# Two products of the attention stage move from VectorE to GpSimd

## The edit

GpSimd makes the product of r and k (`rk`) and the product of the middle weights (`mid_w`), at the head of its work on each pair, ahead of that pair's three masks. The first scan of the next pair waits for the middle weights of this one, since it overwrites their inputs.

```diff
@@ VectorE, mid_up(n)
                 if n:
                     dve.wait_ge(r_ready, n)
-                if n >= 2:
-                    dve.wait_ge(mid_rows_ready, n - 1)
+                    dve.wait_ge(mid_w_ready, n)
                 V.tensor_tensor_scan(decay[:, 0:SCAN], wrk_sb[i][:, 0:SCAN], ones_at[:, :], 0.0, ALU.mult, ALU.add).then_inc(mid_up_ready, 1)
@@ VectorE, products(n)
-                V.tensor_tensor(mid_w[n % 2][:, :], rows[:, NC:2 * NC - 1, WHOLE], rows[:, 1:NC, WHOLE], ALU.mult).then_inc(mid_w_ready, 1)
@@ VectorE, r_inputs(n)
-                if n:
-                    dve.wait_ge(bonus_full, 2 * n - 1)
-                V.tensor_tensor(rk[:, :], r, k, ALU.mult).then_inc(rk_ready, 1)
@@ GpSimd
             for n in range(PAIRS):
+                i = n % 3
+                r, k = wrk_sb[i][:, 2 * SCAN:2 * SCAN + S], wrk_sb[i][:, 2 * SCAN + S:]
+                pool.wait_ge(ld_rk[i], 16 * (n // 3 + 1))
+                if n:
+                    pool.wait_ge(r_ready, n)
+                    pool.wait_ge(bonus_full, 2 * n - 1)
+                nc.gpsimd.tensor_tensor(rk[:, :], r, k, ALU.mult).then_inc(rk_ready, 1)
+                rows = decay[:, :].rearrange("p (g m) -> p g m", m=ROW)
+                pool.wait_ge(mid_up_ready, n + 1)
+                if n >= 2:
+                    pool.wait_ge(mid_rows_ready, n - 1)
+                nc.gpsimd.tensor_tensor(mid_w[n % 2][:, :], rows[:, NC:2 * NC - 1, WHOLE], rows[:, 1:NC, WHOLE], ALU.mult).then_inc(mid_w_ready, 1)
                 for s in range(3):
                     pool.wait_ge(a_copied, 3 * n + s + 1)
```

## The computation

```python
# r, k, v, w: (4, 8, 768, 48), u: (8, 48)
for t in range(S):
    kt, vt, rt, wt = k[:, :, t], v[:, :, t], r[:, :, t], w[:, :, t]
    cur = np.einsum('bhd,bhe->bhde', u[None] * kt, vt)
    y[:, :, t] = np.einsum('bhd,bhde->bhe', rt, state + cur)
    state = wt[:, :, :, None] * state + np.einsum('bhd,bhe->bhde', kt, vt)
# y, as 3072 tokens of 384, then goes through _moe_ref and _moe2_ref
```

## Baseline

| | before |
|---|---|
| time, median of 3 runs | 382.23 us (382.04 to 382.82) |
| the profiled execution | 381.14 us, its span 379.4 us |
| busy, whole span | PE 350.0, DVE 281.1, ACT 221.5, POOL 116.4 us |
| DVE busy between 40 and 70 us | 29.86 of 30.00 us |
| PE, ACT, POOL busy between 40 and 70 us | 28.25, 24.54, 8.87 us |
| first scan, second scan (L1205, L1216) | 1770 ns each, 16 of each |
| product of r and k (L1237), middle weights (L1212) | 944 and 310 ns between 60 and 125 us |

### Profiler output for the unedited kernel

One profiled execution on the slowest core, in us unless ns is written; L12 is line 12 of the kernel. 1 busy time (PEld: TensorE's weight loads), 2 busy tenths in 40 slices (PEclk: granted clock), 3 DMA queues, 4 the chain that ended last, 5 costly groups with the idle time before them and its releaser, 6 DMA issues.

```text
span 379.4 us, 14811 instructions
## 1 busy us (share of the span) xinstructions
PE 350.0 (92%) x5880; PEld 268.0 (71%) x5880; DVE 281.1 (74%) x564; ACT 221.5 (58%) x681; POOL 116.4 (31%) x179
## 2 busy tenths in 40 slices
PE   6699899999899999989999999999999999999880
PEld 6478777777777788665777777777777777655360
DVE  7999999999999834695667676767676767650281
ACT  3778788877788874334565656565656566411060
POOL 4443322233322260063333322223333222463000
PEclk9989999999999999999999999999999999999996
DMA  7987665676656997104067399585958587959738
GB/s 299 417 315 256 263 221 202 223 244 259 257 216 189 391 411 299 67 2 136 22 229 312 120 384 336 220 352 188 319 221 332 203 338 300 395 193 381 277 154 344
DMA packets 31267, 97.58 MB, mean 257 GB/s; under 512 B 4030, under 2 KB 14378, under 8 KB 29690
## 3 DMA queue, kind: packets, MB, share of 16 engines
q1 hardware_dynamic: 29434, 93.81, 65.9%
q0 software_dynamic: 1792, 3.17, 2.7%
HBM read 85.53 MB, written 11.45 MB: 256 GB/s over the span
## 4 chain that ended last, share of the span: by engine, by line
PE 49%; DVE 6%; DMA 6%; issue 2%; POOL 2%; ACT 1%; SPq 0%; DVEq 0%; POOLq 0%
PE a_bank L762 19%; PE y_bank L771 18%; DMA combs<-free_rows,put_i 3%; DMA weights_of<-combs 3%; PE a_bank L627 2%; DVE x_all L1540 2%; PE sums_bank L695 1%; POOL combs L1596 1%; PE a_bank L822 1%; PE y_bank L588 1%; PE y_bank L583 1%; PE ktok_bank L635 1%; PE sums_bank L635 1%; PE y_bank L595 1%; DVE free_rows L1524 1%
## 5 line engine op out<-in xcount | busy, mean ns | idle before, releaser
L771 PE MATMUL y_bank<-w_sb,work 128*32 128x192 f32 x1664 | 78.6, 326 | 0.4 <-ACT work L1121 0.4
L762 PE MATMUL a_bank<-w_sb,work 128*32 128x256 f32 x1248 | 77.9, 382 | 0.0
L771 PEld LDWEIGHTS y_bank<-w_sb,work 128*32 128x32 f32 x1664 | 65.3, 110 | 8.2 <-DVE work L1386 0.8
L1576 POOL TENSOR_SCALAR_AFFINE_SELECT a_sb<-a_sb 128x512 f32<-128x512 f32 x48 | 43.9, 925 | 87.0 <-ACT a_sb L1006 87.0
L762 PEld LDWEIGHTS a_bank<-w_sb,work 128*32 128x32 f32 x1248 | 42.3, 109 | 25.6 <-issue 13.0
L1094 ACT ACTIVATE work<-work 32x96 f32<-32x96 f32 x108 | 30.4, 281 | 41.3 <-PE a_bank L762 39.0
L1016 ACT ACTIVATE bonus_v<-v_sb,bonus 128x48 f32<-128x48 f32 x192 | 45.0, 320 | 14.0 <-DVE x_all L1250 13.9
L1430 DVE TENSOR_TENSOR ys<-work 32x192 f32<-32x192 f32 x104 | 36.3, 349 | 10.0 <-ACT work L1121 9.3
L1386 DVE STREAM_TRANSPOSE work<-hid 128x256 f32<-128x256 f32 x53 | 23.6, 445 | 25.4 <-PE y_bank L771 23.4
L562 PE MATMUL a_bank<-r_in,k_in 64*128 64x128 f32 x384 | 31.0, 295 | 0.1
L1381 DVE COPY work<-work 32x96 f32<-32x96 f32 x108 | 26.5, 246 | 3.5 <-PE a_bank L762 0.4
(11 more groups left out here) (311 smaller groups left out, 575.7 us busy)
## 6 DMA issues: line engine op xcount, KB each, us to landing
w_sb<-in_moe_w SPq DMA_DIRECT2D x20, 1536.0 KB, 8.3
e_sb<-in_moe_w SPq DMA_DIRECT2D x9, 1536.0 KB, 12.0
wrk_sb<-in_wrk SPq DMA_DIRECT2D x16, 768.0 KB, 7.2
wrk_sb<-in_wrk SPq DMA_DIRECT2D x15, 780.0 KB
v_sb<-in_vt SPq DMA_DIRECT2D x16, 288.0 KB, 2.8
tokens<-x_all SPq DMA_DIRECT2D x4, 1152.0 KB, 21.9
out<-x_all SPq DMA_DIRECT2D x12, 384.0 KB, 3.9
x_all<-in_moe_w SPq DMA_DIRECT2D x2, 1536.0 KB, 9.6
```

Of the source, the lines that this page charges most:

```text
L762: last = nc.tensor.matmul(out[SUB * g:SUB * (g + 1), 0:FB], x[:, kk, :], w1_sb[j][:, kk, FB * g:FB * (g + 1)], start=(kk == 0), stop=(kk = ...
L771: last = nc.tensor.matmul(bank[4][SUB * g:SUB * (g + 1), 0:YW], h_t[:, SUB * k:SUB * (k + 1)], w2_sb[j][:, k, d:d + YW], start=(b == 0), s ...
L1576: nc.gpsimd.affine_select(out=x, in_=x, compare_op=ALU.is_gt, fill=0.0, base=0, pattern=[[0, 2], [0, 2], [1, C]], channel_multiplier=-1).t ...
```

## Timing with the edit

Run time went up by 3.9%.

The kernel went from 382.13 us to 396.70 us (medians of 8 runs each; 396.30 to 398.69 after): a ratio of 1.0389, 95% interval 1.0370 to 1.0409. The change costs 14.6 us.

The account below looks back on a forecast made before the run. VectorE was taken to set the pace at 8.10 us a pair; exclusive operations sum to 8.1 packed, about 8.4 expected, +0.3 over some 14 pairs, +4 us. Predicted 386.3 us, range 380.5 to 392.5.

Parts of the forecast that it names:

- VectorE sets the pace before: Attention pairs before the change: VectorE has no idle time, 8.10 us a pair; TensorE idles 0.58 us a pair.
- the way to a faster end that the prediction named: Product fits between VectorE's operations, pair falls to TensorE's 7.52 us, kernel ends at 375 us; chance of faster 0.22.
- the two engines shut each other out: VectorE operations with two SBUF inputs and GpSimd ones reading SBUF go one at a time; masks 0.64, up to 1.90 us.
- 1.09 us come off VectorE: Per pair, the product of r and k and the middle weights leave VectorE, together 1.09 us.
- the product's 0.87: Product of r and k on VectorE: recorded 0.94 us, about 0.87 of the pitch, taken off each pair.
- The middle weights' 0.22: Middle weights on VectorE: recorded 0.31 us, about 0.22 of the pitch, taken off each pair.
- the product starts about when k_in ends, r_in then waits some 0.75 us: VectorE's r_in held up by GpSimd's product of r and k, about 0.75 us a pair.
- The one row that priced the product, 1.48 us: GpSimd's product of r and k priced from the same 128x768 form, 1.48 us with VectorE idle, once per pair.
- the masks behind them and so the next pair move back: ScalarE gets the middle weights later, so its copies, the masks and the next pair move back; no separate size given.
- The sum of 8.4 us: Expected pair after the change: about 8.4 us, +0.3 over some 14 pairs, +4 us for the kernel.
- its named terms on VectorE: Per pair: 1.09 us off VectorE, r_in's wait some 0.75, next scan's hand-over loss about 0.25.
- the packing: Two scans, k_in, r_in, three masks, product and middle weights in turn: 8.1 us a pair if perfectly packed; it won't pack.

## Review

### Why the prediction was right in direction and wrong in size

The cause of the slowdown, outright: GpSimd's product of r and k and r_in, VectorE's weighing of r, can't run at once, and the middle weights stood behind that product. r_in went from 0.93 to 2.51 us, 1.58 more, while the change was to take 1.09 us off VectorE; and because the middle weights come behind the product on GpSimd, their delay runs through ScalarE and the masks back to the next product. A pair went from 8.10 to 9.01 us, and the last pair's first scan moved back by 13.70 us; the kernel lost 14.6. Each half was undone by itself and both together: with GpSimd only storing zeros for as long as the product takes, a pair took 8.33 us; with the middle weights put ahead of the product, 8.44; with both, 7.62.

- That VectorE sets the pace before, at 8.10 us a pair, and TensorE stands next at about 7.5: right. With GpSimd only storing and the middle weights handed over first, the pair of 7.62 us had VectorE wait for TensorE. That was also the way to a faster end that the prediction named (7.52 us a pair); the product, which reads, closed it.
- That the two engines shut each other out: right. With GpSimd storing for 1.84 us without reading, r_in took 0.93 us beside it; with GpSimd multiplying, 2.51 us.
- That 1.09 us come off VectorE: the product's 0.87, yes. The middle weights' 0.22, no: moving these alone brought 0.07 us a pair, and the gap from the reciprocal to the second scan went only from 0.38 to 0.27 us.
- The step that failed: "the product starts about when k_in ends, r_in then waits some 0.75 us" (k_in is VectorE's weighing of k). The product started 0.11 us before r_in, one operation later than supposed, so that next to nothing of it ran beside the chain over the chunk states, and r_in stood for 2.51 - 0.93 = 1.58 us. With the product alone moved to GpSimd it did run from the end of k_in, and r_in stood for 0.97 us: the 0.75 was too low even there. The one row that priced the product, 1.48 us, was of another operation of the same shape, with one factor repeated along the row and VectorE idle only for its first 0.93 us; here the product takes 1.80 at the least.
- That ScalarE gets the middle weights later and so "the masks behind them and so the next pair move back": right, but no time of its own was put on it. With the middle weights put ahead of the product the pair took 8.44 us and the kernel 388.59 us, so the order costs 0.57 us a pair: about 0.45 in r_in, which stood 1.13 us there instead of 1.58, and the rest in the first scan, which no longer waits for the weights. It is also why the product started so late: the three masks began at 67.11, inside the second scan, the first of them stood until that scan ended, and they were done only at 71.1.
- The sum of 8.4 us: its named terms on VectorE, 8.10 - 1.09 + 0.75 + 0.25, make 8.01 and not 8.4. The direction rested on the packing instead: 8.1 us if the operations that shut each other out follow without a gap, and about 0.3 for what won't pack. Measured, the named terms are 0.87 off for the product, 0.08 off for all else, 1.58 on for the wait of r_in and 0.28 on in the hand-over to the next scan, which makes 9.01. Against 8.01 that is 1.00 us more: 0.83 in the wait of r_in, 0.14 in the middle weights, 0.03 in the hand-over (0.16 of its 0.28 were lost with the product moved alone, too, without any hand-over of weights). That the kernel with the weights ahead came out at about 8.4 is luck: r_in stood longer there than forecast, and no hand-over was left.
- The range of 380.5 to 392.5 us rested on 8.4 us a pair. A pair of 9.01 us is 0.91 over the 8.10 of before, and over 15 pairs that is 13.7 us, which leads beyond 392.5.

The Trainium skill, "SBUF — State Buffer", section "Who interferes with whom", says that a VectorE instruction with two SBUF inputs contends with a GpSimd instruction that reads SBUF and not with one that only writes it. The runs agree: r_in took 2.51 us beside the product and 0.93 us beside stores. The same section says that the order of issue decides who stands: r_in behind the product here, and the product behind k_in (2.51 us recorded) when it was moved alone.

What stays open: the last 1.0 us of the 16.1 between the two profiled executions, behind attention, wasn't followed, and no kernel was run in which the masks, too, were kept off the scans.

### What to carry to other kernels

In this kernel, work on GpSimd that reads SBUF was free only beside VectorE's operations with one SBUF input, whose other input comes from PSUM: the addition into x_all, beside which a mask takes its 0.63 us, and the chain over the chunk states, which keeps its 0.74 us beside the product. Count such windows before the move (here these two, about 0.65 us a pair each; the masks took one of them before the change and, moved back, both after it) and lay the new work into them: the product, moved alone, was paid in full. Put the short result that another engine waits for ahead of the long one on the same in-order queue, and price such a hand-over around the whole loop that it closes, not only at the engine that waits first. Where a recorded duration grows while nothing in the operation changed, as a median mask's from 0.638 to 1.346 us here, look for a wait that no semaphore shows.

### What the runs showed of the hardware that was not expected

- An operation of five columns on GpSimd is recorded at 0.20 us when VectorE lets it read and at 0.91 us when it must wait for r_in: on this stage size says little about duration.
- The chain of waits of the kernel after doesn't name VectorE at all between 63.88 and 73.78 us, though VectorE's r_in and scans are what its masks and middle weights stood behind; only leaving the reads out showed it (9.01 to 8.33 us a pair).
- With GpSimd only storing and the middle weights handed over first, the pairs alternated between 7.32 and 7.91 us instead of settling at one distance.
